# The V product of a head pair in two stretches instead of one, in an attention and MLP kernel

## The edit

The V product of a pair becomes two stretches of two key tiles each. Tiles 0 and 1 of pair n run in slot 3 of the pair itself, tiles 2 and 3 in slot 1 of pair n+1. The waits for the V tiles and for the scaled product of the pair before (`x_ready`) go with the first stretch. A new semaphore, `pv_half`, counts first stretches, and the tanh that reuses the buffers of key tiles 0 and 1 waits for it instead of `pv_done`.

```diff
--- before.py
+++ after.py
@@ -153,6 +153,7 @@
         part_ready = sem("part_ready")
         fold_done = sem("fold_done")
         inv_step = sem("inv_step")
+        pv_half = sem("pv_half")
         pv_done = sem("pv_done")
         x_ready = sem("x_ready")
         win_rounded = sem("win_rounded")
@@ -412,7 +413,10 @@
             def tanh(group):
                 act.wait_ge(scores_done, group + 1)
                 if group >= PROBS:
-                    act.wait_ge(pv_done, (group - PROBS) // NQ + 1)
+                    if (group - PROBS) % NQ < 2:
+                        act.wait_ge(pv_half, (group - PROBS) // NQ + 1)
+                    else:
+                        act.wait_ge(pv_done, (group - PROBS) // NQ + 1)
                     act.wait_ge(tile_summed, group - PROBS + 1)
                 act.activation(p[group % PROBS][0:QT, :, :], score_bank(group)[0:QT, :, 0:S], ACT.Tanh,
                                scale=cap_sb[0:QT, 3:4]).then_inc(tanh_done, 1)
@@ -685,17 +689,18 @@
                         last = pe.matmul(dst, k_hi[j][:, e, keys], q, start=False, stop=True)
                 last.then_inc(scores_done, 1)
 
-            def times_v(n):
-                pe.wait_ge(v_in[n % 2], 32 * (n // 2 + 1))
-                if n > 0:
-                    pe.wait_ge(x_ready, n)
-                for g in range(NQ):
+            def times_v(n, keys):
+                if keys[0] == 0:
+                    pe.wait_ge(v_in[n % 2], 32 * (n // 2 + 1))
+                    if n > 0:
+                        pe.wait_ge(x_ready, n)
+                for g in keys:
                     pe.wait_ge(exp_done, NQ * n + g + 1)
                     probs = p[(NQ * n + g) % PROBS]
                     for e in range(2):
                         last = pe.matmul(pv_ps[e * D:(e + 1) * D, 0:S], v[n % 2][:, e, g, :], probs[0:QT, e, :],
                                          start=(g == 0), stop=(g == NQ - 1))
-                last.then_inc(pv_done, 1)
+                last.then_inc(pv_half if keys[0] == 0 else pv_done, 1)
 
             def fold_sums(n):
                 pe.wait_ge(part_ready, n + 1)
@@ -782,7 +787,9 @@
                 n, g = slot // NQ, slot % NQ
                 scores(slot)
                 if g == 1 and n > 0:
-                    times_v(n - 1)
+                    times_v(n - 1, (2, 3))
+                if g == 3:
+                    times_v(n, (0, 1))
                 if g == 2 and n > 0:
                     fold_sums(n - 1)
                 if slot in IN_TILE_0:
@@ -795,7 +802,7 @@
                 mlp(slot, 1)
             all_in, all_out = range(DC), range(FC)
             transpose_ln(TAIL - 1)
-            times_v(PAIRS - 1)
+            times_v(PAIRS - 1, (2, 3))
             mlp_out(TAIL - 1, 0, all_out)
             fold_sums(PAIRS - 1)
             mlp_out(TAIL - 1, 1, all_out)
```

## What the kernel has to compute

```python
B, H, S, D = 4, 12, 448, 64                       # attention
scores = cap * np.tanh((q @ k.T / np.sqrt(D)) / cap)
attn = np.exp(scores - scores.max(-1, keepdims=True))
x = (attn / (attn.sum(-1, keepdims=True) + 1e-09)) @ v
x = x.transpose(0, 2, 1, 3).reshape(B * S, H * D)  # 1792 x 768

h = x @ w_in                                       # 768 x 1024
e = np.exp(h - h.max(-1, keepdims=True))
solu = h * e / (e.sum(-1, keepdims=True) + 1e-09)
ln = (solu - mean(solu)) / np.sqrt(var(solu) + 1e-06) * g_ln
out = ln @ w_out                                   # 1024 x 768
```

## The kernel as it stood

| what | value |
|---|---|
| time, median of 3 runs | 462.29 us (459.39 to 462.73) |
| profiled execution, its own time | 458.13 us |
| its span in the profile | 456.3 us |
| TensorE (PE) busy | 427.0 us, 94% |
| VectorE (DVE) busy | 272.8 us, 60% |
| ScalarE (ACT) busy | 258.5 us, 57% |
| GpSimd (POOL) busy | 178.3 us, 39% |
| chain of waits, share of PE / DVE / ACT / POOL | 80% / 7% / 4% / 4% |
| V product (L696), 384 matmul instructions | 78.6 us busy, mean 552 ns |
| granted TensorE clock, mean | 0.992 |

### Profiler output for the unedited kernel

The page is one execution under the profiler, slowest core; times in us unless marked ns, Lnnn a source line. Parts: engine busy times, 40 slices in busy tenths (PEclk is TensorE's granted clock), DMA queues, the critical chain, the costliest instruction groups (busy, mean ns, idle before and its releaser), DMA issues.

```text
span 456.3 us, 5993 instructions
## 1 busy us (share of the span) xinstructions
PE 427.0 (94%) x2152; PEld 318.4 (70%) x2152; DVE 272.8 (60%) x425; ACT 258.5 (57%) x296; POOL 178.3 (39%) x206
## 2 busy tenths in 40 slices
PE   5788885997999999999999988999999999999997
PEld 1233343665776768787787868678778778889997
DVE  6879887868655855655556564474575541454440
ACT  5978886678765675466554644576466532122211
POOL 2065851861682662551725508048061003220000
PEclk9999999899999999999999998999999999999999
DMA  7845441342443222221322302322210000000001
GB/s 238 231 129 161 144 141 55 95 153 59 119 118 103 78 89 71 80 88 30 116 60 79 98 22 77 100 71 90 77 38 18 0 36 35 2 0 37 17 36 52
DMA packets 25758, 36.97 MB, mean 81 GB/s; under 512 B 4224, under 2 KB 23936, under 8 KB 25728
## 3 DMA queue, kind: packets, MB, share of 16 engines
q1 hardware_dynamic: 25728, 36.59, 26.2%
HBM read 31.07 MB, written 5.51 MB: 80 GB/s over the span
## 4 chain that ended last, share of the span: by engine, by line
PE 80%; DVE 7%; ACT 4%; POOL 4%; issue 3%; DMA 1%; SPq 0%; POOLq 0%; DVEq 0%; ACTq 0%
PE pv_ps L696 15%; PE h_ps L726 8%; PE h_ps L728 7%; PE h_ps L727 7%; PE out_ps L760 7%; PE out_ps L761 6%; PE out_ps L762 6%; PE s_ps L684 6%; PE s_ps L685 6%; PE s_ps L740 3%; ACT p L417 3%; DVE inv_rows L543 1%; DVE x_ring L556 1%; PE pv_ps L762 1%; PE pv_ps L761 1%
## 5 line engine op out<-in xcount | busy, mean ns | idle before, releaser
L417 ACT ACTIVATE p<-s_ps,cap_sb 112x896 f32<-112x896 f32 x96 | 96.4, 1005 | 88.9 <-PE s_ps L685 76.9
L527 DVE TRANSPOSE_TENSOR_REDUCE tile_sum<-p 128x28 f32<-128x896 f32 x96 | 105.7, 1105 | 49.4 <-ACT p L423 49.2
L423 ACT ACTIVATE p<-p,cap_sb 112x896 f32<-112x896 f32 x96 | 109.1, 1137 | 3.0
L696 PE MATMUL pv_ps<-p,v 112*64 112x448 f32 x384 | 78.6, 552 | 0.0
L726 PE MATMUL h_ps<-win_hi,x_lo 128*128 128x512 f32 x144 | 59.8, 415 | 9.9 <-POOL x_lo L364 9.4
L760 PE MATMUL out_ps<-wout_hi,lnt_lo 128*128 128x384 f32 x176 | 61.9, 351 | 2.9 <-ACT out_rows L462 2.9
L684 PE MATMUL s_ps<-q_mix,k_lo 128*112 128x448 f32 x144 | 53.9, 375 | 7.1 <-ACT p L417 7.1
L761 PE MATMUL out_ps<-wout_lo,lnt_hi 128*128 128x384 f32 x176 | 60.0, 341 | 0.0
L762 PE MATMUL out_ps<-wout_hi,lnt_hi 128*128 128x384 f32 x176 | 60.0, 341 | 0.0
L728 PE MATMUL h_ps<-win_hi,x_hi 128*128 128x512 f32 x144 | 56.5, 392 | 0.0
L727 PE MATMUL h_ps<-win_lo,x_hi 128*128 128x512 f32 x144 | 56.4, 391 | 0.0
(11 more groups left out here) (93 smaller groups left out, 621.1 us busy)
## 6 DMA issues: line engine op xcount, KB each, us to landing
q_raw<-qT SPq DMA_DIRECT2D x72, 112.0 KB, 2.6
k_raw<-kT SPq DMA_DIRECT2D x72, 112.0 KB, 2.7
v<-vP SPq DMA_DIRECT2D x48, 112.0 KB, 2.3
out<-out_rows SPq DMA_DIRECT2D x28, 192.0 KB, 1.9
solu<-w_in SPq DMA_DIRECT2D x6, 512.0 KB, 3.5
out_rows<-w_out SPq DMA_DIRECT2D x8, 384.0 KB, 3.8
x_ring<-qT SPq DMA_DIRECT2D x6, 224.0 KB, 3.5
x_ring<-kT SPq DMA_DIRECT2D x6, 224.0 KB, 3.6
```

The source lines that it names most:

```text
L417: act.activation(p[group % PROBS][0:QT, :, :], score_bank(group)[0:QT, :, 0:S], ACT.Tanh, scale=cap_sb[0:QT, 3:4]).then_inc(tanh_done, 1)
L423: act.activation(rows, rows, ACT.Exp, bias=cap_sb[0:QT, 4:5], scale=cap_sb[0:QT, 1:2]).then_inc(exp_done, 1)
L527: dve.tensor_reduce(tile_sum[:, g, :], p[group % PROBS][:, :, :].rearrange("p e (b j) -> p (e b) j", j=32), AX.X, ALU.add, apply_transpose ...
L696: last = pe.matmul(pv_ps[e * D:(e + 1) * D, 0:S], v[n % 2][:, e, g, :], probs[0:QT, e, :], start=(g == 0), stop=(g == NQ - 1))
```

## On the chip

The edit cost 3.4% of the run time.

With the change the kernel took 478.32 us (median; 475.92 to 478.88), beside 462.51 us for the kernel before in the same session: a ratio of 1.0339, with a 95% interval of 1.0273 to 1.0406. It is slower by 15.8 us. The forecast was 471 us, 460 to 479.

The account below looks back on a forecast made before the run. TensorE was taken to bound the kernel once the second part's work fills the slots; before that, attention and loading share the bound. Terms: 462.3 + 8 (waits) + 4 (breaks) - 3 (tanh), about 471 us, range 460 to 479.

Parts of the forecast that it names:

- New waits at the late pairs: First stretch at slots 47, 63, 75, 95 waits for VectorE's scaling: 3.3 us, then 1 to 2 us each; sum 7 to 9.
- The early pairs, "I count 0": In early pairs ScalarE's 1.9 us return, but next scores queue behind a waiting stretch; scaling loop stays near 10 us: 0.
- The breaks: Each further V product stretch breaks the flow of matmuls on TensorE: about 0.15 to 0.2 us, times 24, is 4 us.
- Removed waits on tanh: Waits on tanh that the change removes may return 2 to 3 us.
- the buffers freed earlier were not awaited: The tanh taking such a buffer also needs scores that TensorE computes after the V product; no size given.

## Looking back

### Why the prediction was right in direction and too low

A pair takes four slots, 0 to 3, one for each key tile; slot 47 is slot 3 of pair 11. The main cause of the 15.8 us is where the first half of the V product, the first stretch, stands: in slot 3 of its own pair it opens the PSUM bank that still holds the product of the pair before, so TensorE, which works in order, must wait until VectorE has scaled that product, and at the early pairs the scores behind the stretch come later as well. With the same two stretches one slot later the kernel took 462.5 us beside 462.0 before. That time has a higher granted clock in it (0.989 on average, beside 0.982); at equal clock the splitting as such costs some 4 us, an estimate from the mean spans and clocks.

*New waits at the late pairs, put at 7 to 9 us.* Right. The wait at slot 47 was put at 3.3 us and measured 3.29; the three others, at slots 63, 75 and 95, at 1 to 2 us, and were 1.49 each. With the wait alone added to the old kernel it took 469.2 us, 7.2 more than before. With the change at the late pairs alone it took 469.1 us, 8.0 more; that is not the waits alone, but waits and breaks less the waits that went.

*The early pairs, "I count 0".* This step failed, and it is 7 to 9 us: with the early pairs left as they were, the change cost 8.0 us and not 15.8. The sum took the loop from scaling to scaling to stay near 10 us: scaling, stretch, scores, MLP, scores, stretch, fold of the sums into the bank, scaling. Through TensorE that loop is as long as was said (its fold ended at 66.37, 8.44 us after the scaling, and inversion and scaling take 1.9 more); it did not decide. The scaling stands in VectorE's queue behind the tile sum of slot 1 and a weight split, and the tile sum needs exp, tanh and the scores of slot 1. Before, those scores started 2.64 us after the scaling ended (55.17 after 52.53, slots 18 to 21); now they start 4.30 us after it (62.23 after 57.93), since a stretch of 1.65 us and the scores of slot 0 come ahead of them. Of these 1.66 us the period shows 0.9, because before, VectorE itself came to the tile sum some 0.4 us after its exp (an estimate from a row that merges two sums), and the split waited 0.23 us for GpSimd. So the scaling came every 11.4 us instead of every 10.5. Two runs bear this out. Moving the weight split, 0.98 us, behind the scaling brought the period back to 10.45 us and the time to 470.2 us, ratio 1.0206. And with both stretches in the next pair, where the first one also starts 0.1 us behind the scaling (52.28) but the scores of slot 0 stand ahead of it, the scores of slot 1 start 3.35 us after the scaling and the period is 10.57 us. What gives such a step away is in the trace before the change:

```profile
55.17 1.01 PE L681 MATMUL s_ps<-x_ring 64*112 64x448 f32 x4
...
60.18 1.02 DVE L565 SCALAR_TENSOR_TENSOR wout_lo<-out_rows,gain_sb,wout_hi 128x768 fp32r<-128x768 f32 x1 [0.23 <-POOL wout_hi L348]
...
60.45 0.37 PE L706 MATMUL pv_ps<-part_sum,fold 128*128 128x14 f32 x2
...
61.11 0.23 DVE L539 TENSOR_SCALAR inv<-pv_ps,cap_sb 128x14 f32<-128x14 f32 x1
```

The inversion at 61.11 came right behind a weight split that ended at 61.20 (the rows overlap a little), and not behind the fold, which ended at 60.82; VectorE's queue was already the later of the two.

*The clock, which the prediction left out.* TensorE's waits in the early pairs, 1.3 to 2.1 us before, are 1.2 to 3.1 us after. Behind those of 3.06, 2.12, 2.12 and 2.29 us the granted clock stood at half, at 1.2 instead of 2.4 GHz, and each fall cost about 1.7 us of TensorE's work (from 83.5 us on, 3.5 us at a granted 0.51, for one); the stretch behind one of them took 2.88 us instead of 1.72. The Trainium skill ("TensorE: Matmul & The Clock Gate", What's actually happening) says that the clock knows two levels and that the lower is the one without activity. The trace agrees on the levels: the eight matmul instructions of a stretch took 1.72 us at one and 3.26 at the other. With TensorE kept busy in those waits, by matmuls that nobody reads, the falls there were gone and the time was 471.9 us, 4.4 to 6.4 less. But the kernel before has falls too, and the two profiles overstate the difference: the profiled execution before had a clock of 0.992, its median run 0.981; the changed kernel 0.971 and 0.979. An estimate by the median spans (460.2 and 476.6 us, times one less the clock) is that the lower clock took 8.7 us before and 10.0 after. By it about 1 us of the 15.8 is more clock loss, and the rest is there at full clock. Where the falls of the median run before lie no trace shows.

*The breaks, put at 0.15 to 0.2 us each, 4 us.* Too small in the trace: 0.36 us for a further stretch, since the stretch itself starts 0.10 us late and the matmul behind it holds the next back 0.11 us longer, besides the 0.15 us counted. The Trainium skill ("TensorEngine Tiling (Array Packing)", Key Properties) says that a change of tiling mode drains TensorE; the V product uses tiles of 64 columns between matmuls of 112 and 128 columns, and the trace shows a loss at both ends of a stretch. Whether the mode or something else makes it was not tried. The kernel with both stretches in the next pair has all the breaks and took only 0.5 us more than before, but at the higher clock; its late pairs are 0.34 us longer each, 3.75 us for the last eleven, and its early pairs, where TensorE waits in any case, no longer.

*Removed waits on tanh, 2 to 3 us.* Right as far as named: 2.7 us of waiting on tanh went. The 2.7 us of waiting on the copy of the output rows that also went were not foreseen. Most of both had stood where the first stretch or its wait now stands (108.32 and 275.22 in the trace before). That the buffers freed earlier were not awaited holds: in the trace before, ScalarE waits for no V product.

Late pairs alone, the forecast makes 8 for the waits, 2.8 for 17 of the 24 breaks and 3 off, 7.8 us; 8.0 were measured. That it comes so near is in part luck: the breaks, 17 times 0.36 or 6.1 us, and the waits that went, 5.4 us, were both put too low, and the two errors mostly cancel. The 7 us between the forecast of 471 and the 478 measured are, in the main, the early pairs.

### What to carry to other kernels

Splitting a product that accumulates in a bank does not only move work: it opens the bank earlier, and the reader of the last result must have finished by then. Before moving it, look for the operation that frees the bank and follow that engine's own queue back, since what stands ahead of it there counts as much as the data that it needs. Read the granted clock of several runs beside that of the profiled one before a difference between two profiles is put down to the clock.

### What the runs showed of the hardware

The clock fell behind waits of 2.12 us in the changed kernel (at 45.05 and 69.44), and did not behind a wait of 2.11 us in it (58.03), nor behind one of 2.32 us in the kernel before (108.32). In the old kernel with the early wait added it fell behind 2.32 us at that same place (110.98) and even behind 1.30 us (62.97), and did not behind 2.15 us (75.36). So the length of a wait alone did not tell whether the clock fell. The same kernel ran at mean clocks of 0.978 to 0.989 in one session, and its times went with them: 462.78 us at 0.978, 459.18 us at 0.989.
